# State and kb turned from 104 rows, tensor groups in another order, and two heads per product in the steps without front

### What is the reference?

```python
for t in range(S):
    y[:, :, t] = einsum('bhd,bhde->bhe', rt, state)
    Sa = einsum('bhde,bhe->bhd', state, at)
    state = state * wt[:, :, None, :] - einsum('bhd,bhe->bhde', Sa, bt) + einsum('bhd,bhe->bhde', vt, kt)
x = moe(y)          # gated layer, 320 -> 1024 -> 320, mixing over the 768 tokens
return moe2(x)      # 320 -> 1024, 3-tap convolution, gate, -> 320
```

### Which lines change?

- The transposes of z and of kb_t read 104 rows (`HW = HP + D`) against a 104-wide part of the identity, where they read 128 rows against all of it. The rows left out are never used.
- In steps without front, the product of the state with a takes two heads at a time (64 columns of a, 80 of z) in place of one. For that a_t is laid out with the head innermost but one.
- TensorE's order in a step with front. Before: w, k, b, a turned; x; z turned; p; ar; y's first part; r turned; kb turned; z's product; v turned; y's second part; g. After: w, k, b turned; x; z turned; a turned; p; ar; y's first part; r turned; v turned; z's product; y's second part; kb turned; g.
- ScalarE copies kb_n after vp_t, where it did so before r_t. DVE scales k, a, b in this order, where it was k, b, a. The factor -1 moves from a_t to e_t, ar_sb and s_sb.
- The waits follow. SyncE's load of v waits for z_full too, and the turning of w waits for kbn_out in every step with front.

```diff
+    HW = HP + D
 # SyncE, load of v
                     sp.wait_ge(vt_full, cv + 1)
+                    sp.wait_ge(z_full, cv + 1)
                     load_v(cv + RV)
 # ScalarE
-  act.activation(s_sb[:, c % 2], ..., ACT.Copy).then_inc(s_out, 1)
+  act.activation(s_sb[:, c % 2], ..., ACT.Copy, scale=-1.0).then_inc(s_out, 1)
...
-                if u is not None:
-                    act.wait_ge(kbn_full, u + 1)
-                    ...
-                    act.activation(kb_n[:, u % RK], ...).then_inc(kbn_out, 1)
                 ur = unit(s - R_LAG)                      # r_t copies
...
                 if c is not None:                         # vp_t copy, vt_out
...
+                if u is not None:
+                    act.wait_ge(kbn_full, u + 1)
+                    ...
+                    act.activation(kb_n[:, u % RK], ...).then_inc(kbn_out, 1)
 # DVE
-  for half, bank, full, done in ((0, p2[:, 1], k_full, k_scaled), (1, p3[:, 1], b_full, b_scaled)):
+  scale(0, p2[:, 1], k_full, k_scaled)
                     dve.wait_ge(a_full, u + 1)
                     dve.wait_ge(e_done, u + 1)
-  dve.scalar_tensor_tensor(out=a_t[:, u % RA]..., in0=p2[:, 0], scalar=-1.0, in1=e_t..., op0=ALU.mult, op1=ALU.mult)
+  dve.tensor_tensor(a_t[:, u % RA].rearrange("p b c n t -> p n (b c) t"), p2[:, 0]..., e_t..., ALU.mult)
+  scale(1, p3[:, 1], b_full, b_scaled)
-  dve.tensor_tensor(ar_sb..., p1[:, 0]..., mask..., ALU.mult)
+  dve.scalar_tensor_tensor(out=ar_sb..., in0=p1[:, 0]..., scalar=-1.0, in1=mask..., op0=ALU.mult, op1=ALU.mult)
-  dve.tensor_tensor(e_t..., e_run, e_inv..., ALU.mult)
+  dve.scalar_tensor_tensor(out=e_t..., in0=e_run, scalar=-1.0, in1=e_inv..., op0=ALU.mult, op1=ALU.mult)
 # TensorE
+            def turned(bank, tiles):
+                for n, tile in enumerate(tiles):
+                    last = pe.transpose(bank[:, n * P:n * P + HW], tile, ident[0:HW, 0:HW])
+                return last
...
-                    if c:
-                        pe.wait_ge(vt_out, c)
-                    elif u is not None:
+                    if u is not None:
                         pe.wait_ge(w_moved, 2 * un)
                         pe.wait_ge(kbn_out, u)
                     transposes(p3[:, 0], four(raw["w"][pair % 2], un % 2)).then_inc(w_full, 1)
...
-                    transposes(p2[:, 0], four(raw["a"][pair % 2], u % 2)).then_inc(a_full, 1)
...
+                    if u is not None:
                         # as before, 32 products of one head, a_t[rows, uh % RA, be, par, h % 4, :]
+                    else:
+                        for n in range(PAIRS):
+                            uh, j1 = units_of(c)[n // 2], n % 2
+                            for be, bi in SIDES:
+                                rows = slice(bi * HP, bi * HP + D)
+                                last = pe.matmul(p0[bi * HP:(bi + 1) * HP, be, n * 2 * D:(n + 1) * 2 * D],
+                                                 a_t[rows, uh % RA, be, par, 2 * j1:2 * j1 + 2, :].rearrange("p x t -> p (x t)"),
+                                                 z[rows, be, 2 * n:2 * n + 2, 0:D], start=False, stop=True, skip_group_check=True)
...
-  last = transposes(p1[:, be], [z[:, be, 2 * n:2 * n + 2]... for n in range(4)])
+  last = turned(p1[:, be], [z[0:HW, be, 2 * n:2 * n + 2]... for n in range(4)])
                     last.then_inc(s_full, 1)
+                if u is not None:
+                    wait_raw(pe, "a", a_in, u)
+                    transposes(p2[:, 0], four(raw["a"][pair % 2], u % 2)).then_inc(a_full, 1)
...
-                if u is not None:                 # kb turned, ahead of z's product
-                    ...
-                        last = transposes(p3[:, c2], [kb_t[:, c2, q, :] for q in range(4)])
-                    last.then_inc(kbn_full, 1)
+                def turn_v():
+                    if u is not None:
+                        pe.wait_ge(w_moved, 2 * min(u + 2, NU))
+                        pe.wait_ge(b_scaled, u + 1)
+                    elif c:
+                        pe.wait_ge(vt_out, c)
+                    ...
                 if c is not None:
                     pe.wait_ge(p_out, 2 * c + 2)
+                    if u is not None:
+                        turn_v()
                     pe.wait_ge(kbn_out, units_of(c)[1] + 1)
                     # z's product, z_full
-                if c is not None:                 # v turned, vt_full
-                    ...
+                    if u is None:
+                        turn_v()
                 # y's second part, y_full
+                if u is not None:
+                    pe.wait_ge(k_scaled, u + 1)
+                    pe.wait_ge(b_scaled, u + 1)
+                    if c is not None:
+                        pe.wait_ge(vt_out, c + 1)
+                    else:
+                        pe.wait_ge(w_moved, 2 * min(u + 2, NU))
+                    for c2 in range(2):
+                        last = turned(p3[:, c2], [kb_t[0:HW, c2, q, :] for q in range(4)])
+                    last.then_inc(kbn_full, 1)
                 # g: as before, a_t[rows, u % RA, :, c2, j, :]
```

More of the change, by code:

```diff
@@ L40, in attention_memory @@
         t.e_t = sb("e_t", [P, RE, 4, 2, 2, C])
-        t.a_t = sb("a_t", [P, RA, 4, 2, 2, C])
+        t.a_t = sb("a_t", [P, RA, 2, 2, 4, C])
         t.prod = sb("prod", [P, C * C // 8])
@@ L538, in _ @@
                         act.wait_ge(y_full, c - 1)
-                    act.activation(s_sb[:, c % 2], free(p1[:], 0, [[P, 8], [HP, 2], [1, D]]), ACT.Copy).then_inc(s_out, 1)
+                    act.activation(s_sb[:, c % 2], free(p1[:], 0, [[P, 8], [HP, 2], [1, D]]), ACT.Copy, scale=-1.0).then_inc(s_out, 1)
                 n = wsg_tile(s)
@@ L574, in _ @@
                                        ACT.Copy).then_inc(p_out, 1)
-                if u is not None:
-                    act.wait_ge(kbn_full, u + 1)
-                    if u >= RK:
-                        act.wait_ge(y_full, last_use(u - RK) + 1)
-                    act.activation(kb_n[:, u % RK], free(p3[:], 0, [[P, 8], [HP, 2], [1, D]]), ACT.Copy).then_inc(kbn_out, 1)
                 ur = unit(s - R_LAG)
@@ L588, in _ @@
                                        p1[rows, 1].rearrange("p (n t) -> p n t", t=P), ACT.Copy).then_inc(r_out, 1)
[L589 to L592, removed]
                 if c is not None:
@@ L598, in _ @@
                                    ACT.Copy).then_inc(vt_out, 1)
+                if u is not None:
+                    act.wait_ge(kbn_full, u + 1)
+                    if u >= RK:
+                        act.wait_ge(y_full, last_use(u - RK) + 1)
+                    act.activation(kb_n[:, u % RK], free(p3[:], 0, [[P, 8], [HP, 2], [1, D]]), ACT.Copy).then_inc(kbn_out, 1)
+                if s == 0:
+                    load_side(a, "a", 1, a_in)
+                if u is not None and u >= R_LAG and u % 2 == 1 and u // 2 + 2 < NU // 2:
+                    load_side(w, "w", u // 2 + 2, w_in)
                 cy = chunk(s - LAG - 1)
@@ L657, in _, with scale @@
                     decay = r_scan[:].rearrange("p (n c) t -> p n c t", c=2)
-                    for half, bank, full, done in ((0, p2[:, 1], k_full, k_scaled), (1, p3[:, 1], b_full, b_scaled)):
+                    def scale(half, bank, full, done):
                         dve.wait_ge(full, u + 1)
-                        if half == 0 and u:
-                            dve.wait_ge(g_full, u)
                         dst = free(kb_t[:], half * C, [[HP, 8], [4 * P, 2], [1, C]])
                         dve.tensor_tensor(dst, bank.rearrange("p (n c t) -> p n c t", c=2, t=C), decay, ALU.mult).then_inc(done, 1)
+                    if u:
+                        dve.wait_ge(g_full, u)
+                    scale(0, p2[:, 1], k_full, k_scaled)
                     dve.wait_ge(a_full, u + 1)
@@ L667, in _ @@
                         dve.wait_ge(x_full, last_use(u - RA) + 1)
-                    dve.scalar_tensor_tensor(out=a_t[:, u % RA].rearrange("p n b c t -> p (n b c t)"), in0=p2[:, 0], scalar=-1.0,
-                                             in1=e_t[:, u % RE].rearrange("p n b c t -> p (n b c t)"), op0=ALU.mult,
-                                             op1=ALU.mult).then_inc(a_scaled, 1)
+                    dve.tensor_tensor(a_t[:, u % RA].rearrange("p b c n t -> p n (b c) t"), p2[:, 0].rearrange("p (n x t) -> p n x t", x=4, t=C),
+                                      e_t[:, u % RE].rearrange("p n b c t -> p n (b c) t"), ALU.mult).then_inc(a_scaled, 1)
+                    scale(1, p3[:, 1], b_full, b_scaled)
                 n = wsg_tile(s)
@@ L675, in _ @@
                     dve.wait_ge(ar_full, cy + 1)
-                    dve.tensor_tensor(ar_sb[:].rearrange("p b h t -> p (b h) t"), p1[:, 0].rearrange("p (n t) -> p n t", t=C),
-                                      free(mask[:], 0, [[0, 16], [1, C]]), ALU.mult).then_inc(ar_done, 1)
```

(50 more changed lines are left out.)

### Where does the old version spend its time?

How to read it: one execution, slowest core, us unless ns; L and a number is a source line. 1 busy time by engine, 2 the same in 40 slices (tenths; PEclk the granted TensorE clock), 3 DMA queues, 4 the chain that set the end, 5 groups by cost and what they waited for, 6 DMA issues and landing times.

```text
span 841.2 us, 27176 instructions
## 1 busy us (share of the span) xinstructions
PE 775.2 (92%) x11941; PEld 718.9 (85%) x11941; DVE 533.7 (63%) x802; ACT 395.4 (47%) x545; POOL 297.0 (35%) x548
## 2 busy tenths in 40 slices
PE   4766998999999897988898999999999999999998
PEld 4666887888888786777788999999999999999998
DVE  5985676776877664343458479524785347753485
ACT  2223434444354344454455177711877127661285
POOL 5188883681870888850011200202003020030200
PEclk9988988999999999898999999999999999999999
DMA  8996755766666557346160010100101001100001
GB/s 113 142 138 97 125 98 113 134 106 124 111 118 111 91 121 139 67 94 152 37 200 1 1 39 19 48 1 1 38 22 46 1 1 38 51 16 1 1 1 47
DMA packets 242977, 58.93 MB, mean 70 GB/s; under 512 B 229392, under 2 KB 239020, under 8 KB 242860
## 3 DMA queue, kind: packets, MB, share of 16 engines
q1 hardware_dynamic: 195148, 48.34, 29.4%
q10 hardware_dynamic: 47712, 8.85, 6.6%
HBM read 43.01 MB, written 14.16 MB: 68 GB/s over the span
## 4 chain that ended last, share of the span: by engine, by line
PE 49%; POOL 27%; DMA 8%; SPq 6%; issue 5%; DVE 3%; ACT 2%; ACTq 0%; POOLq 0%; DVEq 0%
PE p L1118 42%; POOL t_pair L501 8%; POOL t_half L498 8%; POOL t_half L501 5%; POOL prod L498 5%; PE p L1210 3%; SPq L412 2%; PE p L759 1%; SPq L286 1%; DMA t_pair<-m_scratch 1%; DMA stage<-in_moe_w_sg_dram 1%; SPq L318 1%; DMA t_pair<-m_more 1%; DMA t_scratch<-t_pair 1%; SPq L377 1%
## 5 line engine op out<-in xcount | busy, mean ns | idle before, releaser
L1433 POOL TENSOR_TENSOR big<-stage,big 128x1024 fp32r<-128x1024 f32 x12 | 28.7, 2396 | 251.0 <-DVE stage L1373 251.0
L1118 PE MATMUL p<-xs,w 128*128 128x384 f32 x560 | 110.1, 335 | 0.0
L1118 PE MATMUL p<-wsg_hi,big 128*128 128x384 f32 x384 | 98.5, 335 | 2.2 <-ACT stage L1272 1.8
L1118 PEld LDWEIGHTS p<-xs,w 128*128 128x128 f32 x560 | 98.5, 188 | 0.3
L498 POOL TENSOR_TENSOR t_half<-t_pair 128x30 f32<-128x30 f32 (+14 forms) x120 | 67.6, 563 | 69.5 <-DMA t_pair<-m_more 40.5
L1118 PE MATMUL p<-wo,big 128*128 128x320 f32 x576 | 87.3, 309 | 0.0
L1118 PEld LDWEIGHTS p<-wo,big 128*128 128x128 f32 x576 | 85.3, 188 | 1.2 <-issue 1.2
L501 POOL TENSOR_TENSOR t_pair<-t_pair,t_half 128x30 f32<-128x30 f32 (+14 forms) x120 | 69.1, 576 | 9.4
L1118 PEld LDWEIGHTS p<-wsg_hi,big 128*128 128x128 f32 x384 | 69.6, 188 | 3.1 <-ACT stage L1272 2.5
L535 ACT ACTIVATE x_sb<-p 32x320 f32<-32x320 f32 x48 | 20.5, 427 | 109.5 <-PE p L825 108.9
L1282 ACT ACTIVATE big<-tmp 128x768 fp32r<-128x768 f32 x16 | 13.6, 848 | 95.5 <-DVE tmp L1393 95.5
(11 more groups left out here) (158 smaller groups left out, 1713.5 us busy)
## 6 DMA issues: line engine op xcount, KB each, us to landing
raw_r<-in_r_dram SPq DMA_DIRECT2D x48, 80.0 KB, 3.4
x_scratch<-y_t ACTq DMA_DIRECT2D x48, 80.0 KB
vp<-in_v_dram SPq DMA_DIRECT2D x88, 40.0 KB, 2.5
out_dram<-stage SPq DMA_DIRECT2D x11, 320.0 KB, 2.3
stage<-in_moe_w_sg_dram SPq DMA_DIRECT2D x6, 384.0 KB, 4.3
tmp<-x_scratch SPq DMA_DIRECT2D x3, 768.0 KB, 4.4
raw_b<-in_b_dram SPq DMA_DIRECT2D x24, 80.0 KB
stage<-in_b_dram SPq DMA_DIRECT2D x20, 80.0 KB, 3.0
```

The source lines that it names most:

```text
L1118: last = pe.matmul(out_of(p, half), l, r, start=step == 0 and first, stop=step == steps - 1 and not part)
L1433: pool.tensor_tensor(dst, src, hi.bitcast(F32), ALU.subtract).then_inc(sem_, 1)
```

### How fast was the old version?

| what | value |
|---|---|
| median of 3 runs | 845.48 us (841.79 to 845.68) |
| profiled execution, its own time | 842.96 us |
| its span in the profile | 841.2 us |
| PE (TensorE) busy | 775.2 us, 92% |
| DVE busy | 533.7 us, 63% |
| ACT (ScalarE) busy | 395.4 us, 47% |
| POOL (GpSimd) busy | 297.0 us, 35% |
| PE busy, 200 to 250 us of the span, granted clock | 47.45 us, 0.94 |
| PE busy, 250 to 300 us, granted clock | 46.80 us, 0.97 |
| chain that ended last, by engine | PE 49%, POOL 27%, DMA 8%, SPq 6%, issue 5% |

### What happened to the run time?

The edit cost 1.1% of the run time.

| what | before | after |
|---|---|---|
| median | 845.32 us | 855.38 us |
| ratio after to before, 95% interval | | 1.0108 (1.0076 to 1.014) |
| profiled execution, its own time | 842.96 us | 846.97 us |
| its span | 841.2 us | 845.2 us |
| granted clock over the span | 0.961 | 0.939 |

Medians are of all 16 executions of each kernel, while ratios leave out the slow ones, over 1.5% above the fastest of the same kernel (here five after, one of them of 1807.57 us, and one before, of 1818.07 us).

A forecast was written before the change was run, and what follows sets the result against it. GpSimd's elimination loop, not TensorE, was taken to bound steps with front and chunk; only about 2 us in the last steps counted, 845.5 - 2 = 843.5 us, put at 843 us given the runs' spread, range 837.5 to 847.5 us.

The forecast's parts named there:

- The new order: TensorE's reordered groups: said to add and remove no work, so no time was put on it.
- the 16 full steps: Steps with front and chunk: TensorE's saving, 0.3 us each or 5 us in all, becomes waiting for the elimination.
- the loop of GpSimd's elimination: Steps with front and chunk: elimination, two DRAM transfers and SyncE's queue bound them, 62 us for four steps, untouched.
- Turning z and kb from 104 rows: TensorE's turning of z and kb, 1.09 and 1.04 us per step: estimated to save 0.1 to 0.2 us each.
- Two heads per product: TensorE's group at L825: falls from 0.86 us to 0.78 us, the form of L780, saving 0.1 us.
- the last 8 or 9 steps: End of the kernel, where TensorE is most of the chain: 0.2 to 0.3 us per step gives about 2 us.
- The way named to the slower side: Turning of w waits for ScalarE's kb_n copy: 0.3 us lost in 16 steps, 848 us; slower by over 0.5% had 0.12.

### Why was the prediction wrong?

The prediction was 843 us, a small gain, with a range of 837.5 to 847.5 us; the kernel after the change took 855.38 us, by the ratio slower by 1.08%.

**The main cause of the outcome.** DVE (VectorE) scales b after a. In the first eight steps, which prepare a unit and have no chunk yet, that joins a turned, a scaled, b scaled, kb turned and the product g (of a with k and b) into one chain: TensorE stands still for 1.43 us between turning a and turning kb in seven of the eight, where before the change DVE scaled b beforehand and TensorE waited for it in two, 1.6 us each. With this alone moved, in these steps alone, the kernel before took 849.66 us against 840.18 us, ratio 1.0105, as much as the whole change lost (1.0108). With b scaled ahead of a again, the changed kernel, with one head per product everywhere, came down from 854.93 to 844.97 us. The loss is made in the first steps: from the first turning of kb to the eighth it was 60.5, 67.8 and 65.3 us in the three traces with b after a, and 52.2, 52.6, 52.7, 53.1 and 55.2 us in the five with b ahead. The first product with t_sb, the inverted triangle, started at 85.4, 92.7 and 95.8 us with b after a, and at 79.9 us twice, 80.7, 80.9 and 84.1 us with b ahead.

**What else the change holds, and how it adds up.** The rest of the change is a gain and a larger loss. The two-head products with the layout and the moved factor -1, alone on the kernel before, gained: 837.48 against 841.77 us. The changed kernel with b ahead of a took 845.10 us on the same chip, so what differs between these two, the turning from 104 rows and the orders of TensorE, ScalarE and SyncE's load of v, lost 7.6 us. The balance is 3.3 us to the worse (845.10 against 841.77 us). With the 9.5 us of the order of DVE that is 12.8 us, more than the 10.1 us that the whole change lost by the medians; these come from different chips and do not settle the difference. The turning from 104 rows seems to have some 5 of the 7.6 us (with it the ratio to the kernel before was 1.0018, on another chip, where with the two-head products alone it was 0.9954). Where the rest goes is not shown. One trace of each kernel points at the end of the recurrence: from the store of t_half to the last store of y the four kernels with TensorE's new order took 67.0 to 68.7 us, and the four with the old one 65.4 to 66.0 us.

**How much of the first steps' loss is the clock.** At full clock the one such step seen took 7.1 us against 6.5 us, 0.6 us more, or an estimate of 5 us for eight. The rest goes with the lower level of TensorE's clock: a step with b after a took 10.6 us there, 9.2 us of TensorE's own groups and the same 1.43 us. The windows say so too: in 20 to 80 us TensorE was busy 50.86 us with 419 instructions, where it was busy 42.83 us with 511, so what grew there is its busy time, not its waiting. The printed clock of 20 to 80 us was 0.67, 0.61 and 0.87 in the three kernels with b after a (the 0.87 contradicted by its own durations), and 0.90, 0.84, 0.85, 0.83 and 0.73 in the five with b ahead. That the array sits at the lower level longer with b after a is seen in each of the three traces; what makes it stay there was not tried. The Trainium skill, TensorE: Matmul & The Clock Gate, section "A second HAM failure mode: psum-queue depth-cycling", tells of a bf16 kernel in which short idle times between groups of products come often enough that the clock goes back and forth between half and full rate, while a product at full rate keeps its duration. By that the added wait is paid for a second time in clock. The durations here agree with the two levels (g at 2.00 and 3.68 us) and do not separate that cause from others.

**The new order was put at nothing, since it adds and removes no work, and on the path were put only the 16 full steps, with front and chunk, and the last 8 or 9.** This is the step that failed. Work was counted, and dependences only where a chunk runs. The eight steps at the beginning were never costed, though the profile had the warning: DVE was busy 18.96 of 20 us in 20 to 40 us, and TensorE waited 1.6 us for the scaling of b in two of the three steps there. The runs put 9.5 us in its place (849.66 against 840.18 us). In a stage where one engine waits for another's result, the place of an instruction in the order is a term of the sum.

**In the full steps the loop of GpSimd's elimination was to bound, and TensorE's saving to become waiting.** Held from 150 us on: TensorE was busy 86.67 us in 200 to 300 us, where it was 94.25, and two rounds of the loop, eight steps, took 120.1 us against 120.2. Earlier it did not: ahead of the load of t_pair at 150.78 us the chain that ended last runs mostly through TensorE's groups after the change (from 25 to 141 us), where before it, at 84 to 148 us, it ran through the elimination and SyncE's queue. And 7.6 us less busy is more than the 2 us that 0.3 us per step give; a granted clock of 0.97 in place of 0.95 has a part in it, and the rest is not explained.

**Turning z and kb from 104 rows was to save 0.1 to 0.2 us each.** The durations held, the time did not. z went from 1.09 to 0.93 us, kb from 1.06 to 0.91 us. But the kernel with pairs went from a ratio of 0.9954 to 1.0018 when its z and kb were turned from 104 rows. Why a kernel with shorter groups takes 0.6% more is open. The granted clock of the span was lower with it, 0.954 against 0.965 in the mean of twelve executions each; what lowered it is not shown, and the profiled execution, the second slowest of its kernel, does not settle it.

**Two heads per product were to cost what the product of n with v costs, 0.78 us.** Wrong in size: 1.32 us at full clock and 2.40 us at half, more than the 0.86 us of single heads. Both have 64 weight columns and 80 moving ones, from 32 rows in n with v and 40 in a with z, but n with v takes its rows by one index of the batch and its columns by the other, four combinations, while a with z takes rows and columns by the same index, two. The Trainium skill, TensorEngine Tiling (Array Packing), section "64×64 Mode (4 tiles)", lists the four tiles as the combinations of upper or lower rows with upper or lower columns, and section "Key Properties" says that tiles work independently: by that the product of n with v has four tiles to overlap, a with z two, and the durations agree. The number of rows is not the reason: the product with t_sb reads 64 rows and 80 moving columns over four combinations, with 32 weight columns, and took 0.76 us. The dearer group moved no time to the worse, though: with and without pairs the kernel took 845.10 and 844.97 us, and pairs with what goes with them, alone on the kernel before, took 837.48 against 841.77 us.

**In the last 8 or 9 steps 2 us were to be gained.** Not seen. From the store of t_half to the last store of y the kernel took 356.70 to 422.38 = 65.7 us before and 359.65 to 426.74 = 67.1 us after.

**The way named to the slower side**, that in the full steps the turning of w waits for ScalarE's copy of kb_n, was not the one, and its 848 us was too little: no wait of TensorE for that copy shows in 80 to 320 us of the trace after. The wait that grew, from 3.2 us in all to 10.6 us in 12 to 80 us, stood in front of the turning of kb, in steps that it did not name. The range ended at 847.5 us, 8 us short.

### What carries over to other kernels?

When a change reorders an engine's work, walk through each kind of step on its own, the first ones of a pipeline above all: an order that is free where many groups run side by side can close a chain where few do. There, give the next engine first what it waits for (here b, ahead of a), and count the length of the chain, not the work. A saving on an engine that waits elsewhere was worth nothing here, but a delay at the start of the pipeline came out at the end: of 4.7, 12.0 and 15.1 us at the first product with t_sb, 4.4, 11.8 and 8.4 us were left at the last store of y, so in two of three traces almost all of it. And when a change has several parts, time them apart: here a gain of 4 us from one part hid half of what two others lost.

### What did the runs show of the hardware?

- The printed clock can be wrong at the start of a span. With b scaled after a in the first steps alone, the records print 1.00 for 20 to 45 us, and every group in it takes nearly twice its time at full clock (the product g 3.68 against 2.00 us, four transposes 1.06 against 0.60 us). The Trainium skill, TensorE: Matmul & The Clock Gate, section "Seeing it yourself", warns that records of the clock gate have been unreliable; this trace agrees. Compare the duration of one fixed group before trusting the figure.
- Four transposes of 128 columns took 0.60 us at full clock and 1.06 us at the lower level. The Trainium skill, TensorE: Matmul & The Clock Gate, section "Part 4: PE-mode transpose", says that the full rate does not engage for transposes; here they ran at it (before the change, at 25 to 27 us), between products, and the measurement decides.
- With the same 64 weight columns and 80 moving ones, 16 products of 40 rows over two of the four corners of the array took 1.32 us, and 16 of 32 rows over all four took 0.78 us. A corner is one half of the rows with one half of the columns.
